# Attention: the prefix over segments on GpSimd instead of VectorE, with the preparation paced anew

**Trace summary.** One profiled execution on the slowest core, in us unless ns is written; L12 is line 12 of the kernel. 1 busy time (PEld: TensorE's weight loads), 2 busy tenths in 40 slices (PEclk: granted clock), 3 DMA queues, 4 the chain that ended last, 5 costly groups with the idle time before them and its releaser, 6 DMA issues.

```text
span 2781.7 us, 50051 instructions
## 1 busy us (share of the span) xinstructions
PE 2452.2 (88%) x22055; PEld 2169.1 (78%) x22055; DVE 1602.9 (58%) x2475; ACT 918.7 (33%) x1485; POOL 255.2 (9%) x199
## 2 busy tenths in 40 slices
PE   2466665666799999999999999999999999999999
PEld 1365555555678888789999999998999999999898
DVE  6999999899598888663344333333333333333333
ACT  3244432443398999621111111111111111111111
POOL 0000000000066666400000000000000000000000
PEclk8566665657699999999999999999999999999999
DMA  2012220221240000100000000000000000000001
GB/s 79 2 37 62 62 62 11 75 62 39 67 170 1 1 1 1 46 23 1 23 24 0 23 23 23 0 23 23 1 23 24 1 23 23 23 1 23 1 12 57
DMA packets 62280, 82.03 MB, mean 29 GB/s; under 512 B 27504, under 2 KB 44144, under 8 KB 62064
## 3 DMA queue, kind: packets, MB, share of 16 engines
q1 hardware_dynamic: 62064, 78.83, 8.6%
HBM read 64.67 MB, written 14.16 MB: 28 GB/s over the span
## 4 chain that ended last, share of the span: by engine, by line
PE 76%; DVE 16%; issue 4%; ACT 3%; DMA 1%; SPq 0%; POOL 0%; DVEq 0%; ACTq 0%
PE bank L822 23%; PE bank L823 23%; PE bank L824 23%; DVE W L430 5%; DVE KQ L430 3%; DVE entry L430 2%; ACT W L619 1%; PE bank L363 1%; DVE blk L562 1%; PE bank L399 1%; PE bank L376 1%; DVE TOT L430 1%; PE bank L312 1%; DVE QK L430 1%; DMA entry<-in_a_im 1%
## 5 line engine op out<-in xcount | busy, mean ns | idle before, releaser
L1185 ACT ACTIVATE Hh<-bank 128x512 fp32r<-128x512 f32 x384 | 229.6, 598 | 1315.3 <-PE bank L824 1315.3
L1133 DVE SCALAR_TENSOR_TENSOR Hl<-bank,Hh 128x512 fp32r<-128x512 f32 x384 | 265.4, 691 | 522.4 <-ACT Hh L1185 522.0
L822 PE MATMUL bank<-W2h,Hh 128*128 128x384 f32 x1536 | 514.2, 335 | 0.0
L824 PE MATMUL bank<-W2h,Hl 128*128 128x384 f32 x1536 | 514.1, 335 | 0.0
L823 PE MATMUL bank<-W2l,Hh 128*128 128x384 f32 x1536 | 513.6, 334 | 0.0
L1149 DVE SCALAR_TENSOR_TENSOR acc<-bank,Pw,acc 128x384 f32<-128x384 f32 x336 | 207.7, 618 | 412.9 <-PE bank L824 412.0
L824 PE MATMUL bank<-x_rest,W1l 128*128 128x512 f32 x960 | 374.9, 390 | 0.0
L823 PE MATMUL bank<-x_rest,W1h 128*128 128x512 f32 x960 | 374.7, 390 | 0.0
L822 PE MATMUL bank<-x_rest,W1h 128*128 128x512 f32 x960 | 373.9, 389 | 0.0
L822 PEld LDWEIGHTS bank<-W2h,Hh 128*128 128x128 f32 x1536 | 288.4, 188 | 3.1
L823 PEld LDWEIGHTS bank<-W2l,Hh 128*128 128x128 f32 x1536 | 288.4, 188 | 3.1
(11 more groups left out here) (158 smaller groups left out, 3641.6 us busy)
## 6 DMA issues: line engine op xcount, KB each, us to landing
entry<-in_moe_w SPq DMA_DIRECT2D x32, 768.0 KB, 5.4
x_rest<-x_store SPq DMA_DIRECT2D x10, 768.0 KB, 12.0
entry<-in_a_re SPq DMA_DIRECT2D x8, 576.0 KB, 6.8
entry<-in_a_im SPq DMA_DIRECT2D x8, 576.0 KB, 5.8
entry<-in_q SPq DMA_DIRECT2D x8, 576.0 KB, 6.5
K<-in_k SPq DMA_DIRECT2D x8, 576.0 KB, 7.8
Vs<-in_v SPq DMA_DIRECT2D x8, 576.0 KB, 6.4
x_store<-yh SPq DMA_DIRECT2D x16, 288.0 KB, 3.6
```

The source lines that it names most:

```text
L822: pe.matmul(out, ah, bh, start=first, stop=False)
L824: return pe.matmul(out, al, bh, start=False, stop=last)
L1133: ve.scalar_tensor_tensor(out=Hl[hb][:, f, :], in0=bank[f][:, :], scalar=0.0, in1=Hh[hb][:, f, :].bitcast(F32), op0=ALU.max, op1=ALU.subtr ...
L1185: ac.activation(Hh[hb][:, f, :], bank[f][:, :], ACT.Relu).then_inc(A.sem, A.tick("hidden_high", u, n, f))
```

**Old kernel.**

| | kernel before |
|---|---|
| time, median of 3 | 2786.87 us |
| the profiled execution | 2783.04 us, span 2781.7 us |
| attention (VectorE's last yl ends) | about 749 us of the span |
| VectorE busy, whole span | 1602.9 us (58%) |
| TensorE busy, whole span | 2452.2 us (88%) |
| ScalarE busy, whole span | 918.7 us (33%) |
| GpSimd busy, whole span | 255.2 us (9%), in attention only its first memsets |

**Reference program.**

```python
mag = np.sqrt(a_re * a_re + a_im * a_im)
scale = np.minimum(mag, 0.999) / (mag + 1e-06)
a_re_n, a_im_n = (a_re * scale, a_im * scale)
for t in range(S):                       # S = 768, head_dim = 48, 4 x 8 heads
    new_re = ar * S_re - ai * S_im       # ar, ai: a_re_n, a_im_n at t
    new_im = ar * S_im + ai * S_re
    S_re, S_im = (new_re + kv, new_im)
    y[:, :, t] = np.einsum('bhd,bhde->bhe', q[:, :, t], S_re)
```

**Patch.** ScalarE takes the turned segment totals out of PSUM. GpSimd then makes the five complex products and the copy to EX; the products keep their order, operands and tiles. VectorE's list has empty steps in their place. WEAVE_NATURAL moves the normalisation's end and the group products to earlier level steps (5 and 6 of the list), and has 1, 3 and 2 preparation steps, all empty on VectorE, in the three level steps that follow.

```diff
--- before.py
+++ after.py
@@ -51,7 +51,7 @@
 FQ = FF1 // N_PIECE
 RQ = NF1 // N_PIECE
 RING = 4
-WEAVE_NATURAL = (2, 1, 1, 2, 2, 4, 5, 6, 2, 3, 2, 1)
+WEAVE_NATURAL = (2, 1, 1, 2, 4, 7, 1, 3, 2, 4, 3, 1)
 WEAVE_TAIL = (0, 0, 1)
 LATER = (0,)
 
@@ -331,7 +331,7 @@
                 yield
                 for _ in DIST:
                     yield
-                pe.wait_ge(V.sem, V.at("before_segment", u))
+                pe.wait_ge(G.sem, G.at("before_segment", u))
                 pe.sem_inc(passed, 1)
                 for c in range(2):
                     pe.matmul(bank[7][:, 2 * P + c * HD:2 * P + (c + 1) * HD], EX[:, c, :, :].rearrange("p h s -> p (h s)"),
@@ -478,17 +478,8 @@
                          both(Cg[:, 1, g - 1, GRP - 1, :]), ts1[:, :, 0, :], ts2[:, :, 0, :], "group_products", u)
                     yield
                 yield
-                ve.wait_ge(T.sem, T.at("segments", u))
-                copy(X0[:, :, :, :].rearrange("p c h s -> p (c h s)"), bank[7][0:HD, 0:2 * P])
-                settle()
-                x = X0
-                for dist in DIST:
-                    cmul(x[:, :, :, dist:], x[:, :, :, 0:NSEG - dist], both(x[:, 0, :, dist:]), both(x[:, 1, :, dist:]),
-                         tk1[:, :, :, dist:], tk2[:, :, :, dist:])
-                    yield
-                copy(EX[:, :, :, 1:].rearrange("p c h s -> p (c h) s"),
-                     x[:, :, :, 0:NSEG - 1].rearrange("p c h s -> p (c h) s"), "before_segment", u)
-                yield
+                for _ in range(len(DIST) + 1):
+                    yield
                 ve.wait_ge(T.sem, T.at("before_segment", u))
                 copy(SPX[:, :, :].rearrange("p c d -> p (c d)"), bank[7][:, 2 * P:2 * P + HD2])
                 settle()
@@ -659,7 +650,13 @@
                     take_turned(u, "decay", i)
                     if i % 2:
                         yield
-                for _ in range(4 + 1 + len(DIST) + 4):
+                for _ in range(5):
+                    yield
+                ac.wait_ge(T.sem, T.at("segments", u))
+                if u:
+                    ac.wait_ge(G.sem, G.at("before_segment", u - 1))
+                copy(X0[:, :, :, :].rearrange("p c h s -> p (c h s)"), bank[7][0:HD, 0:2 * P], "segments_out", u)
+                for _ in range(len(DIST) + 4):
                     yield
                 for part in range(2):
                     for name in ("q", "k"):
@@ -727,6 +724,29 @@
             for b in blk:
                 po.memset(b[:, :, :], 0.0).then_inc(G.sem, G.tick())
             po.memset(AT[:, :, :], 0.0).then_inc(G.sem, G.tick("blocks_cleared"))
+
+            def tt(out, a, b, op, *name):
+                po.tensor_tensor(out, a, b, op).then_inc(G.sem, G.tick(*name))
+
+            def settle():
+                po.wait_ge(G.sem, G.n)
+
+            po.wait_ge(V.sem, V.at("cleared"))
+            for u in range(NU):
+                po.wait_ge(A.sem, A.at("segments_out", u))
+                for dist in DIST:
+                    x, y = X0[:, :, :, 0:NSEG - dist], X0[:, :, :, dist:]
+                    t1, t2 = tk1[:, :, :, dist:], tk2[:, :, :, dist:]
+                    tt(t1, x, both(y[:, 0]), ALU.mult)
+                    tt(t2, x[:, ::-1], both(y[:, 1]), ALU.mult)
+                    settle()
+                    tt(y[:, 0], t1[:, 0], t2[:, 0], ALU.subtract)
+                    tt(y[:, 1], t1[:, 1], t2[:, 1], ALU.add)
+                    settle()
+                if u:
+                    po.wait_ge(T.sem, T.at("before_segment", u - 1))
+                po.tensor_copy(EX[:, :, :, 1:].rearrange("p c h s -> p (c h) s"),
+                               X0[:, :, :, 0:NSEG - 1].rearrange("p c h s -> p (c h) s")).then_inc(G.sem, G.tick("before_segment", u))
 
         def sync_attention():
             def load_natural(u, L, pairs, name):
```

**Estimate beforehand.** VectorE was taken to set the pace in attention, busy 81.8 of a unit's 87 us. From 2786.9 us, 28 us saved over seven units and 6 us lost in the first gave 2765 us, range 2750 to 2787.

**Effect.** About level: a run takes 0.32% more time than it did.

The changed kernel takes 2796.43 us (median of 8 runs, 2793.86 to 2799.24), the kernel before 2787.2 us in the same session (8 runs, 2785.0 to 2788.82). The ratio is 1.0032, 95% interval 1.0022 to 1.0043: slower by 9.2 us. The profiled execution took 2796.43 us with a span of 2795.1 us.

A forecast was written before the change was run, and what follows sets the result against it.

The forecast's parts named there:

- the stretch that leaves VectorE: In each of 8 attention units, VectorE loses one closed stretch, PSUM copy to next scaling of KQ, 6.4 us.
- I estimate 11 us: GpSimd's time for the prefix: twenty products of about 3,100 elements, 9.3 us, plus the copy and eleven dependent waits.
- GpSimd should just fit: In seven woven units, 12 to 13 us from last group product to result, against some 12 us of VectorE work there.
- about 2.4 us: VectorE's wait per woven unit for TensorE's blocks or the prefix, so 4.0 of 6.4 us kept, 28 us over seven.
- the first unit: Its preparation is serial: 11 us plus hops on GpSimd in place of 6.4 us, costing about 6 us.
- the way to the other side: GpSimd takes 18 us on short, strided products; VectorE waits 7 us more a unit; about 2821 us; slower given 0.14.

**Why the prediction was wrong.**

**The main cause.** VectorE's scalings of KQ (the K and Q of the unit, scaled by its decays) are products of two SBUF operands, and a GpSimd product that begins while one runs is held until it has ended. That makes GpSimd's prefix 14.9 us long instead of 10.4 us in a unit whose preparation is woven into the work of the unit before, and VectorE, which had given away 6.4 us of work, waits about 6 us for the result (44.3 us over the seven such units). With those scalings replaced, in the four level steps concerned, by nearly equally long work (1.95 us for 1.75) that reads one operand from PSUM and leaves those decays out, in the kernel before and in the changed one, the change gained 34.1 us (2794.47 to 2760.38 us); with the real scalings it lost 9.2 us (2787.2 to 2796.4 us). The meeting of the two engines is worth about 43 us.

**Right: the stretch that leaves VectorE.** The prediction said that VectorE sets the pace in attention and loses 6.4 us of work in each of 8 units. Its busy time fell by 5 to 6 us a unit, and without the collisions that shortens the seven periods between units by 36.8 us (615.4 to 578.6 us between the same two instructions of the two kernels with PSUM scalings), 5.3 us each.

**Wrong: "I estimate 11 us" for GpSimd, and "GpSimd should just fit".** This is the step that failed. As the time of GpSimd alone the estimate was good: 10.4 us in the first unit. It was carried over into the woven units as if VectorE's work beside it did not matter. There three products met scalings and took 1.4 to 1.55 us more each, 14.9 us in all. The stretch in which it should fit was sized well (12 us forecast, 11.9 us from 373.19 to 385.09 in one such unit of the changed kernel). With 14.9 us in place of 11 in each of seven units the prediction's own sum comes to 2765 + 27 = 2792 us, near the 2796 us measured. The estimate came from GpSimd products of the feed-forward stage, 1294 ns each, and from its memsets. Those products ran beside VectorE instructions that nearly all have an operand in PSUM, and none was held (1284 to 1305 ns in the changed kernel); they say nothing of company with two SBUF operands. The Trainium skill has the rule: the page "SBUF — State Buffer", section "Who interferes with whom", says that a VectorE instruction with two SBUF inputs contends with a GpSimd instruction that reads SBUF. The same page of the Trainium skill, section "SBUF: two separate sides", says that the one of the two that starts first has the shared ports for its whole instruction and the other is blocked fully. The traces agree: with products of two SBUF operands put on VectorE as filler work in the first unit, single GpSimd products of 124 to 248 elements that began under one took 1.84 to 2.12 us alike, against 0.4 to 0.6 us alone, and beside fillers with a PSUM operand they took what they take alone.

**Off in size: VectorE's wait of "about 2.4 us" a unit.** It was 6.03 us before the copy that takes the result (to SPX) in most units (44.3 us over seven), plus small waits for blocks. In the changed kernel with PSUM scalings it was 10.0 us over seven, 1.4 us a unit. So the forecast of 2765 us was too high for a change without collisions, which came to 34 us of gain and not 22, and far too low for the real one. Of the 44.9 us saved in the woven units 44.3 went into this one wait. VectorE's scalings were delayed in turn, for which the sum had no term: those by the decay totals of larger sizes (TOT) have 142.6 us in all against 139.5 us.

**Nearly right: the first unit.** About 6 us more were forecast for the serial preparation; it was 4.6 us. From the last group product to the copy to SPX the changed kernel took 12.4 us, as forecast (12 to 13), but the kernel before took 7.95 us there and not 6.4: it has waits for TensorE's transposes of its own, which the sum left out on that side.

**Right in kind, wrong in its reason: the way to the other side.** The slower end was given as GpSimd paying more for short, strided products, 18 us, with break-even near 14 us. Its time was indeed 14.9 us and the kernel just past break-even, but the short strided products were not dear: 0.3 to 0.6 us each alone.

**Ruled out: the pacing.** With the new order of preparation alone and VectorE still making the prefix the kernel took 2783.6 us, ratio 0.9991 (0.9982 to 1.0000) to the kernel before. And too little room is only half of the story: with one more level step given to GpSimd, its prefix grew from 14.9 to 16.45 us, because it met the added scaling too (a pair of products took 2.30 us in place of 0.79), and the kernel came back only to the time of the kernel before (ratio 1.0003, 0.9994 to 1.0013).

**Left open.** The last unit, with no prefix in it, was 2.1 us longer in the profiled execution of the changed kernel, and 2.5 us longer in the kernel before with PSUM scalings, so it does not need GpSimd's prefix; no run was made to explain it. Of the 43 us, some 34 us are the wait for the prefix's result (44.3 against 10.0 us over seven units) and 3 us the delay of the scalings; the rest was not traced.

**What to carry to other kernels.**

Work given to GpSimd is to be priced by what VectorE runs at the same moment: in these runs a product of two SBUF operands held back a GpSimd product that began under it, even one of 0.44 us (1.84 us then), while one with an operand in PSUM did not. So a chain of many short GpSimd instructions belongs beside VectorE work with a PSUM operand, and a serial stretch of the same kernel gives the price of the chain alone only. When work leaves the engine that sets the pace but its result is still waited for there, the gain is the work less the wait, and the wait has to be estimated with both engines running.

**What the runs showed of the hardware that was not expected.**

- A GpSimd product (both operands in SBUF) that began while a VectorE product of two SBUF operands ran ended 0.3 to 0.5 us after it: the 248-element one at 378.33 us, the scaling at 377.85 us. With such products back to back on VectorE, GpSimd got one product through per VectorE product, about 2 us each.
- The delay goes both ways, and whichever began first was the undisturbed one: scalings of 1.75 us took 2.03 and 1.99 us when a GpSimd product was running as they began, a short product of two SBUF operands 0.75 us in place of 0.35, and back-to-back fillers 1.97 us each.
- A VectorE memset of 1.34 us left a GpSimd product that began under it at 0.61 us, its time alone.
- The product with one PSUM operand (96x384, 0.54 us) left GpSimd at its own speed: 10.5 us for the prefix beside them, 10.4 us beside an idle VectorE.
